# Memory products and first score units in banks of their own, scores' third batch moved, and spread-out operand splits in a fused attention and two-MLP kernel

**Profile.** How to read it: one execution, slowest core, us unless ns; L and a number is a source line. 1 busy time by engine, 2 the same in 40 slices (tenths; PEclk the granted TensorE clock), 3 DMA queues, 4 the chain that set the end, 5 groups by cost and what they waited for, 6 DMA issues and landing times.

```text
span 879.7 us, 14380 instructions
## 1 busy us (share of the span) xinstructions
PE 842.2 (96%) x5224; PEld 700.8 (80%) x5224; DVE 601.7 (68%) x1464; ACT 464.2 (53%) x958; POOL 38.2 (4%) x47
## 2 busy tenths in 40 slices
PE   5888899999999999999989899999999999999998
PEld 2555577777777777877778799999999999999997
DVE  5788876667777766347682677778666668766654
ACT  4677666565655654345443344566444446444443
POOL 1000000010000000021100000000000000000000
PEclk9999999999999999999999999999999999999999
DMA  5142111110111100100104211113111112311101
GB/s 192 44 148 75 43 38 33 43 43 20 39 43 43 44 16 15 48 1 1 48 25 136 80 48 36 38 48 120 49 48 49 49 49 71 98 40 35 47 1 73
DMA packets 62166, 46.56 MB, mean 53 GB/s; under 512 B 6544, under 2 KB 52624, under 8 KB 62096
## 3 DMA queue, kind: packets, MB, share of 16 engines
q1 hardware_dynamic: 62096, 45.64, 17.0%
HBM read 40.91 MB, written 4.72 MB: 52 GB/s over the span
## 4 chain that ended last, share of the span: by engine, by line
PE 90%; DVE 5%; issue 2%; DMA 1%; ACT 1%; SPq 1%; POOL 0%; DVEq 0%; ACTq 0%
PE m_bk L1333 10%; PE tt_bk L1449 9%; PE tt_bk L1451 9%; PE tt_bk L1450 9%; PE s_bk L1356 7%; PE tt_bk L1270 5%; PE s_bk L1222 4%; PE o_bk L1356 4%; PE o_bk L1278 4%; PE s_bk L1501 3%; PE s_bk L1500 3%; PE s_bk L1502 3%; PE s_bk L1250 2%; PE s_bk L1333 2%; PE m_bk L1501 2%
## 5 line engine op out<-in xcount | busy, mean ns | idle before, releaser
L1449 PE MATMUL tt_bk<-xc_hi,wc_hi 128*128 128x384 f32 x476 | 160.1, 336 | 4.3 <-DVE c_u L1089 4.3
L1451 PE MATMUL tt_bk<-xc_hi,wc_lo 128*128 128x384 f32 x476 | 160.2, 337 | 0.0
L1450 PE MATMUL tt_bk<-xc_lo,wc_hi 128*128 128x384 f32 x476 | 160.0, 336 | 0.0
L551 ACT ACTIVATE p_nat<-p_nat,negmax 128x512 f32<-128x512 f32 (+2 forms) x144 | 83.1, 578 | 74.9 <-DVE negmax L856 74.9
L1073 DVE TENSOR_TENSOR wc_lo<-wc_raw,wc_hi 128x768 fp32r<-128x768 f32 x72 | 78.3, 1088 | 30.8 <-ACT wc_hi L616 30.8
L1449 PEld LDWEIGHTS tt_bk<-xc_hi,wc_hi 128*128 128x128 f32 x476 | 89.5, 188 | 10.8 <-DVE c_u L1089 4.6
L1450 PEld LDWEIGHTS tt_bk<-xc_lo,wc_hi 128*128 128x128 f32 x476 | 89.5, 188 | 6.1
L1451 PEld LDWEIGHTS tt_bk<-xc_hi,wc_lo 128*128 128x128 f32 x476 | 89.5, 188 | 0.0
L856 DVE CUSTOM_DVE_ANT_0 p_nat<-s_bk,mask 128x512 f32<-128x512 f32 (+3 forms) x128 | 56.5, 488 | 26.9 <-PE s_bk L1222 26.7
L1270 PE MATMUL tt_bk<-ident,p_nat 128*128 128x128 f32 x400 | 56.8, 280 | 9.5 <-DVE memo L894 5.4
L616 ACT CAST wc_hi<-wc_raw 128x768 fp32r<-128x768 f32 x72 | 64.5, 945 | 1.8 <-DVE wc_raw L1067 1.8
(11 more groups left out here) (198 smaller groups left out, 1800.2 us busy)
## 6 DMA issues: line engine op xcount, KB each, us to landing
wc_raw<-in_moe_w_val SPq DMA_DIRECT2D x36, 256.0 KB, 3.0
wc_raw<-in_moe_w_gate SPq DMA_DIRECT2D x36, 256.0 KB, 3.4
qkT<-in_q SPq DMA_DIRECT2D x16, 288.0 KB, 2.9
qkT<-in_k SPq DMA_DIRECT2D x16, 288.0 KB, 3.2
v_raw<-in_v SPq DMA_DIRECT2D x16, 256.0 KB, 2.7
out<-o_sb SPq DMA_DIRECT2D x15, 256.0 KB, 2.2
w_raw<-in_moe_w_out SPq DMA_DIRECT2D x12, 256.0 KB, 4.5
xT<-in_moe_w_in SPq DMA_DIRECT2D x1, 2048.0 KB, 8.8
```

The lines of the kernel that those rows point to most:

```text
L551: nc.scalar.activation(p_tile(g, tile), p_tile(g, tile), ACT.Exp, bias=negmax[:, n:n + 1], scale=-1.0, accum_out=den[:, n:n + 1]).then_inc ...
L1449: mm(o, hi[:, k, c, :], xc_hi[:, j, c, :], start=start and c == 0, stop=False, skip_group_check=True)
L1450: mm(o, hi[:, k, c, :], xc_lo[:, j, c, :], start=False, stop=False, skip_group_check=True)
L1451: last = mm(o, lo[:, k, c, :], xc_hi[:, j, c, :], start=False, stop=c == 1, skip_group_check=True)
```

**Starting point.**

| | before |
|---|---|
| time, median of 3 (us) | 880.62 (878.45 to 880.78) |
| the profiled execution's own time (us) | 881.66 |
| its span (us) | 879.7 |
| TensorE matmul busy | 842.2 us, 96% |
| VectorE busy / ScalarE busy | 601.7 us, 68% / 464.2 us, 53% |
| chain that ended last | PE 90%, DVE 5%, issue 2% |

**Computes.**

```python
# q, k, v: (4, 8, 576, 64); M_prev: (4, 8, 64, 64); z_prev: (4, 8, 64); beta: (8,)
scores = where(causal, -1e9, scale * q @ k.T)
a = softmax(scores); local = a @ v
q_p = phi(q)                                   # where(q > 0, q, exp(q) - 1) + 1
mem_out = (q_p @ M_prev) / (q_p @ z_prev + 1e-6)
g = sigmoid(beta)
x = g * mem_out + (1 - g) * local              # to (2304, 512)
h = x @ w_in                                   # (512, 1024)
solu = h * softmax(h); ln = layer_norm(solu) * g_ln
x = ln @ w_out1                                # (1024, 512)
out = (sigmoid(x @ w_gate) * (x @ w_val)) @ w_out2   # (512, 1536) twice, (1536, 512)
```

**Change tried.**

- In steps 0 to 4 the memory products go to `m_bk` and no longer to `tt_bk`; the first two turns stand ahead of them, and the copies of those turns stand earlier in the lists of ScalarE and VectorE.
- Step 0's score units each have a bank or a part of one of their own (`t_bk`, `o_bk` and `m_bk` besides `s_bk`), so its batches have no waits on the row maxima, and step 1's first batch waits for two of them and not seven.
- In the steps with a tile the third batch of scores stands behind 18 input products and right ahead of turn 0, where it stood behind 12, with six more input products between it and turn 0.
- The low parts of `w_out` are split elsewhere on VectorE, and the first output products wait only for those that they need.
- In the stretch of tiles 12 to 17 the splits and sums for the second MLP stand between the pieces of each tile's softmax and layer norm, and begin earlier, where they stood in blocks behind them.
- The loads of weight blocks 4 and 5 are issued ahead of those of `w3` 2 to 11, and block 6 after four of them.

```diff
@@ -193,11 +193,15 @@
-        def s_tile(tile):
+        def s_tile(g, tile):
             if tile == TAIL_TILE:
-                return s_bk[:, 0:2, 0:HALF]
+                return (s_bk if g else m_bk)[:, 0:2, 0:HALF]
             u = [tile in unit for unit in UNITS].index(True)
             at = 0 if tile == UNITS[u][0] else keys(UNITS[u][0])
+            if g == 0 and u > 2:
+                return (t_bk[0], t_bk[1], o_bk)[u - 3][:, at:at + keys(tile)]
             return s_bk[:, BANK[u], at:at + keys(tile)]
@@ -206,9 +210,15 @@
-        def memory_part(n):
+        def memory_part(g, n):
             tiles = (MAIN, ST - MAIN)[n]
-            return t_bk[n][:, 0:tiles * 2 * VC].rearrange("p (i h c) -> p i h c", i=tiles, h=2)
+            if g < M0 - 1:
+                o = (m_bk[:, 1, :], m_bk[:, 0, P:512])[n]
+            else:
+                o = t_bk[n]
+            return o[:, 0:tiles * 2 * VC].rearrange("p (i h c) -> p i h c", i=tiles, h=2)
@@ -375,7 +385,7 @@
         W2_HI_MID, W2_HI_END = {4: (0, 1)}, {4: (2, 3, 4), 5: (5, 6, 7)}
-        W2_LO_MEM, W2_LO_PHI = {5: (2, 3, 4)}, {4: (0, 1), 5: (5, 6, 7)}
+        W2_LO_PHI, W2_LO_TILE = {4: (0, 1)}, {5: (2, 3, 4), 6: (5, 6, 7)}
@@ -470,12 +480,15 @@
             sp.wait_ge(h_ready, TILES)
-            for n in range(1, NR + 1):
+            for n in range(1, NR + 3):
                 load_wc(n)
             sp.wait_ge(yt_ready, TILES)
-            for f in range(2, FB2):
+            for f in range(2, 6):
                 load_w3(f)
-            for n in range(NR + 1, STEPS):
+            load_wc(NR + 3)
+            for f in range(6, FB2):
+                load_w3(f)
+            for n in range(NR + 4, STEPS):
                 load_wc(n)
@@ -708,6 +721,8 @@
                     keep_both(g - 2)
+                if g:
+                    keep_pt(g - 1, 0)
                 for n in range(2, 6):
@@ -715,7 +730,6 @@
                 if g:
-                    keep_pt(g - 1, 0)
                     keep_pt(g - 1, 2)
@@ -779,38 +793,40 @@
             moe_square(t + 1, True)
-            moe_y(t, True)
+            split_xc(0, B11)
             moe_x(t + 3, x_done(t + 3))
             moe_exp(t + 2)
+            split_xc(0, B21)
+            moe_y(t, True)
             moe_square(t + 2)
-            act.wait_ge(yt_ok, CT)
             for i in range(t + 1, TILES):
...
                 if i + 2 < TILES:
+                    if i == t + 1:
+                        split_xc(0, T2)
+                    elif i == t + 2:
+                        split_wc(0, 0)
+                    elif i == t + 3:
+                        split_w3(1)
                     moe_exp(i + 2, even)
+                    if i == t + 1:
+                        split_xc(0, T3)
+                    elif i == t + 2:
+                        split_w3(0)
                     moe_square(i + 2, even)
+                    if i == t + 1:
+                        split_xc(0, T1)
+                        split_xc(0, B22)
+                        split_xc(0, T4)
+                    elif i == t + 2:
+                        split_wc(0, 1)
                 else:
...
                 moe_y(i, True)
-                if i == t + 1:
-                    split_xc(0, B11)
-                    split_xc(0, B21)
-                    split_xc(0, T2)
-                elif i == t + 2:
-                    split_xc(0, T3)
-                    split_xc(0, T1)
-                    split_xc(0, B22)
-                    split_xc(0, T4)
-                elif i == t + 3:
-                    split_w3(0)
-                    split_wc(0, 0)
-                    split_wc(0, 1)
-                elif i == t + 4:
-                    split_w3(1)
             for n in range(2, STEPS):
@@ -853,7 +869,7 @@
                         m = mask_tail[:, :].rearrange("p (a n) -> p a n", a=2)
-                    last = nc.vector.tensor_tensor_reduce(out=to, in0=s_tile(tile), in1=m, scale=-SCALE, scalar=3.0e38,
+                    last = nc.vector.tensor_tensor_reduce(out=to, in0=s_tile(g, tile), in1=m, scale=-SCALE, scalar=3.0e38,
                                                           op0=ALU.add, op1=ALU.min, accum_out=negmax[:, c:c + 1])
@@ -882,7 +898,7 @@
                 tiles = part.stop - part.start
-                o = memory_part(n)
+                o = memory_part(g, n)
                 dve.wait_ge(mem_ready, 2 * g + n + 1)
@@ -967,6 +983,7 @@
                     normalize(g - 1, 2)
+                    keep_pt(g - 1, 1)
                 unit_max(g, 2)
@@ -974,9 +991,6 @@
                         split_w1(c)
-                    for f in W2_LO_MEM.get(g, ()):
-                        split_w2(f)
-                    keep_pt(g - 1, 1)
                 unit_max(g, 4)
@@ -1004,24 +1018,26 @@
                 scale_memory(g - 1, 1)
-                for f in W2_LO_MEM.get(g, ()):
-                    split_w2(f)
                 if g < PAIRS:
...
                 keep_pt(g - 1, 1)
+                if g in W2_LO_TILE:
+                    split_w2(W2_LO_TILE[g][0])
                 moe_max(t)
                 keep_pt(g - 1, 3)
+                if g in W2_LO_TILE:
+                    split_w2(W2_LO_TILE[g][1])
                 moe_rows(t)
                 moe_stats(t)
+                if g in W2_LO_TILE:
+                    split_w2(W2_LO_TILE[g][2])
                 if g < PAIRS:
...
                 moe_norm(t)
-                for f in W2_LO_PHI.get(g, ()):
-                    split_w2(f)
@@ -1162,47 +1178,54 @@
-            def rows_and_norm(i, even):
-                moe_rows(i, even, True)
-                moe_stats(i)
-                moe_var(i)
-                moe_norm(i, even)
-            rows_and_norm(t + 1, True)
+            dve.wait_ge(x_ok, 2 * PAIRS)
+            dve.wait_ge(yt_ok, 2 * CT)
+            add_x(0, T1)
+            moe_rows(t + 1, True, True)
+            moe_stats(t + 1)
+            add_x(0, T3)
+            moe_var(t + 1)
+            moe_norm(t + 1, True)
+            add_x(0, T2)
+            add_x(0, T4)
             moe_max(t + 2)
-            rows_and_norm(t + 2, False)
+            low_xc(0, B11)
+            moe_rows(t + 2, False, True)
+            moe_stats(t + 2)
+            low_xc(0, B21)
+            moe_var(t + 2)
+            moe_norm(t + 2, False)
             for i in range(t + 1, TILES):
...
                     moe_max(i + 2, even)
-                    rows_and_norm(i + 2, even)
+                    if i == t + 1:
+                        low_xc(0, T2)
+                    elif i == t + 2:
+                        low_xc(0, T4)
+                    elif i == t + 3:
+                        low_w3(0)
+                    elif i == t + 4:
+                        low_w3(1)
+                    moe_rows(i + 2, even, True)
+                    moe_stats(i + 2)
+                    if i == t + 1:
+                        low_xc(0, T3)
+                    elif i == t + 2:
+                        add_w(0)
+                    elif i == t + 3:
+                        low_wc(0, 0)
+                    moe_var(i + 2)
+                    moe_norm(i + 2, even)
+                    if i == t + 1:
+                        low_xc(0, T1)
+                        low_xc(0, B22)
+                    elif i == t + 3:
+                        low_wc(0, 1)
                 else:
                     pair_step(i + 2 - TILES)
-                if i == t + 1:
-                    dve.wait_ge(yt_ok, 2 * CT)
-                    dve.wait_ge(x_ok, 2 * PAIRS)
-                    add_x(0, T1)
-                    add_x(0, T3)
-                    add_x(0, T2)
-                    add_x(0, T4)
-                elif i == t + 2:
-                    low_xc(0, B11)
-                    low_xc(0, B21)
-                    low_xc(0, T2)
-                    low_xc(0, T3)
-                elif i == t + 3:
-                    add_w(0)
-                    low_xc(0, T1)
-                    low_xc(0, B22)
-                    low_xc(0, T4)
-                elif i == t + 4:
-                    low_w3(0)
-                    low_wc(0, 0)
-                    low_wc(0, 1)
-                elif i == t + 5:
-                    low_w3(1)
             moe_store_x(TILES - 1)
@@ -1219,7 +1242,7 @@
                     a = i * P + c * D
-                    last = mm(s_tile(tile)[c * D:c * D + D, :], qkT[r, g % 2, 0, a:a + D], qkT[r, g % 2, 1, 0:keys(tile)],
+                    last = mm(s_tile(g, tile)[c * D:c * D + D, :], qkT[r, g % 2, 0, a:a + D], qkT[r, g % 2, 1, 0:keys(tile)],
                               start=True, stop=True, skip_group_check=True)
@@ -1228,7 +1251,9 @@
                     pe.wait_ge(k_in, 16 * g + 16)
-                    wait(pe, max_ok, NU * g)
+                    wait(pe, max_ok, NU * g if g > 1 else 2 * g)
+                elif g == 0:
+                    pass
                 elif n == 1:
@@ -1243,7 +1268,7 @@
                 else:
-                    o = s_tile(TAIL_TILE)
```

(21 more changed lines are left out.)

**After the run.** New time over old: 0.9931, so faster.

| | before | changed |
|---|---|---|
| median (us) | 880.7 (878.45 to 881.54, 4 runs) | 874.34 (872.75 to 875.58, 4 runs) |
| ratio | | 0.9931, interval 0.9903 to 0.9958 |
| the profiled execution's own time (us) | 881.66 | 875.58 |
| its span (us) | 879.7 | 873.6 |
| TensorE / VectorE / ScalarE busy (us) | 842.2 / 601.7 / 464.2 | 835.4 / 603.3 / 462.9 |

The kernel is 6.4 us, 0.7%, faster. The same points of TensorE's work in both traces show where the time came from and where it went; start times are in us.

The account below looks back on a forecast made before the run. TensorE, 96% busy, was taken to bound the kernel. From 880.6 us, less 8 (first five steps), less 7 (second MLP's start), plus 5 (moved batch) gave 870.6; predicted 870.5 us, in 8 of 10 cases 862 to 877.

Parts of the forecast that it names:

- the start of the second MLP: At the second MLP's start: a 4.3 us wait, lowered clock and some idle time go through load order and splits; 7 us off.
- the first five steps: In the first five steps: TensorE's idling because its banks come free late is reduced; 8 us off.
- the moved batch: In steps with a tile: scores and copy move 1.4 us later, turn 2 waits about 0.65 us; eleven steps lose 5 us.
- the saving: In steps with a tile: one return less from scores to input products saves perhaps 0.15 us.
- waits for memo: In the first five steps: 5.4 us in all, most hidden by turns ahead of the memory products, in another bank.
- VectorE's load as a floor: In the first five steps: VectorE, 25.4 us busy of 30, sets a floor not far below.
- the clock behind it: Behind the 4.3 us wait at the second MLP's start: lowered clock, 0.94 for 20 us; about 1 us goes.
- earlier splits: Between 430 and 450 us: splits done earlier take perhaps 2 us of the 3 us idle.
- The way to end slower: Stall after moved scores twice as long, 15 us over eleven steps, and splits eating the second MLP's 7 us: about 884 us.

**Why the prediction was right, and which of its terms were off.**

The forecast was faster, 870.5 us within 862 to 877; measured were 874.34 us against 880.7, ratio 0.9931 (0.9903 to 0.9958). Two of the three mechanisms were as forecast: the wait at the start of the second MLP that the order of the loads takes away, and the stall that the moved scores bring. That of the first five steps was not. The forecast took waits off there, and the waits stayed at 18 us; the gain is a faster pace of the matmuls, so that this term came out near its size was luck. The outcome is the sum of about 6 us gained in the first five steps and almost 9 around the start of the second MLP (with both parts of it undone and the batch back the kernel took 0.9933 of before, with neither undone 0.9833), less 8 lost to the moved batch of scores.

- The moved batch: I forecast a loss of 5 us, from a wait of 0.65 us in each of eleven steps less a saving of 0.15 us for one return fewer from scores to input products. The main error of the sum is here. The edit alone, made on the kernel before, cost 8.1 us (889.73 us, ratio 1.0092), and taking it out of the changed kernel brought 867.33 us. The cause is the one named, ScalarE's copy that frees the bank of turn 2: it follows the moved scores by 2.84 us, as before, while turn 2 is due 1.4 us earlier relative to them. I counted the whole 0.8 us from the copy's end (211.32) to turn 2 (212.13) as spare, but a turn starts 0.15 us after such an end at the earliest, so 0.67 us were spare and the wait is 0.75 us by the starts of the instructions. And the saving does not show: a step grew by 0.74 us. With that copy ahead of a relu of 0.67 us the step fell from 24.91 to 24.34 us, and with the batch moved by three products instead of six to 24.26 us, where 24.18 is the length before.
- The first five steps: I forecast 8 us, by taking the waits for memo (the scaled memory read-out) and half of those for the row maxima off, with only VectorE's load as a floor. The part alone gave 5.9 us (875.99 us, ratio 0.9933), and not by that path. The waits for memo went, 5.4 us, but those for the row maxima did not get less (5.7 us before, 6.5 after), and those for ScalarE's copies of turned blocks rose: turn 4 waits for the copy of turn 2, and behind four exponentials and the splits that copy came so late that TensorE stood 2.04, 1.09, 1.09 and 2.32 us. All in all TensorE waited 18.3 us up to step 5 before and 18.0 after, while its busy time for the same matmuls fell from 58.76 to 53.38 us. With step 0's scores in banks of their own the matmuls reach their faster pace at about 10 us, in the kernel before at about 31 us, and no term of the forecast was for this. With step 0's old banks the kernel took 879.21 us, 4 us more than the changed kernel beside it, with nearly the same sum of waits (18.1 and 17.8 us); that leaves about 2 us for the turns and the memory products. An earlier copy of turn 2 gave 2.4 us back.
- The start of the second MLP: I forecast 7 us, 4.3 for the wait behind the loads of `w3` (the second MLP's output weights), 1 for the clock behind it and 2 from earlier splits. From the first product of the second MLP to the end the trace shows 6.0 us, and up to there 1.5 us from the end of the attention steps. The 6.0 are the wait and the clock: 4.3 us, and an estimate of 1.6 us from a granted clock of 0.98 and 0.94 in two stretches of 20 us (470 to 510 us), which is 1.00 in both after the change. The old order of loads cost 5 us (880.63 us, ratio 0.9987) and brought a wait of 4.07 us back, while VectorE stood 7.55 us for the weight block. The splits alone are worth about 1 us and not 2, because the 5.6 us of waits that they take away are paid for with 5.0 us of waits for ScalarE's copy of the first MLP's output; with that copy ahead of the last splits 3.2 us came back.
- The way to end slower, a stall twice as long and tiles delayed by splits, had the right places in it, but its 884 us does not follow from its parts: 10 us more of stall and 7 us of gain lost on top of 870.6 make 887.6. The stall was 1.15 times what I worked out and not 2, and the delay of the tiles was real but smaller than what the splits saved.

What stays open. First, how the gain of the splits and that of the loads divide exactly. With both undone and the batch back the kernel took 0.9933 of before, with neither undone 0.9833, so together they are worth 8.8 us, while undone one at a time from the changed kernel they cost 5 and about 1. Each of these ratios is uncertain by 1.0 to 1.4 us to either side, so most of the 2.5 us in between can be that. Second, what the later low splits of `w_out` do: no run had them alone. Third, why a slow stretch of the clock falls where it does: kernels with the same first five steps began step 5 between 68.6 and 71.4 us in their profiles.

**What to carry to other kernels.**

Moving producer work later in a saturated engine's list is free only up to the slack between the last copy that it releases and the first instruction that needs that copy. Here the slack was 0.67 us: three products (0.69 us) were almost free, six cost 0.74 us in each step, though in the kernel before TensorE had shown no wait for that copy from 110 to 350 us. Before placing work between the pieces of a chain, follow each in-order list to the copy that the critical engine needs next, and put that copy first. And when a wait names a small vector operation, look at what that engine stood for before it: 4.3 us of TensorE's waiting for a sum were VectorE's 7.7 us of waiting for a load that had been queued behind ten others. Last, do not read a gain as waits removed before comparing both the waits and the busy time of the same instructions: here the waits of the first five steps were 18 us with and without the change, and 5.4 of the 6.0 us came out of the busy time.

**What the runs showed of the hardware.**

In the first 30 us the pace of TensorE differed with how its work was broken up. In the kernel before, whose first batches stand apart by 0.93, 0.97 and 0.63 us, eight score matmuls still take 1.99 us at 15.85, sixteen shorter ones 1.98 us at 18.72, and eight take 1.09 us only at 33.05. In the changed kernel, where step 0's scores follow one another without a gap from 4.66 us on, the sixteen take 1.09 us at 13.84, right behind a wait of 2.55 us. With nothing but step 0's old banks put back they take 1.99 us at 18.30, and the faster pace is first seen at 23.63 us (eight matmuls of 64x256 in 0.66 us, where they took 1.13 at 10.41). So the banks are what brought the faster pace forward; that the gaps between the batches held it back is argued, as no run changed the gaps by themselves. These are TensorE's two levels, 1.2 and 2.4 GHz, by the lengths; yet the granted clock of the windows reads 1.00 over 12 to 25 us in the kernel before, so at the start of a program the lengths of equal instructions tell more than that column. The Trainium skill (TensorE: Matmul & The Clock Gate, What's actually happening) states that the default is the throttled level and that activity releases it; the trace agrees.

A single wait of 2.04 or 2.32 us, after a stretch in which TensorE was 4.8 us busy of 9, or 4.7 of 7, was followed by a granted clock of 0.64 and 0.62 over 4.5 us. With those waits cut to 0.44 us the clock read 1.00 there, though in that kernel it read 0.81 over the 9 us before the first. The wait alone does not decide it: of nine profiles with the same first five steps, five show the two slow stretches behind these two waits, and in two (867.33 and 866.68 us, the batch wholly or half back) the same waits were followed by 1.00, with one slow stretch from 12 to 18 us instead. Step 5 began at 68.76 and 68.62 us in those two and at 71.1 to 71.4 in the five. Such a difference between single profiles is not the work of an edit.

Starting to start, a wait was worth more than its idle time: 0.75 us for 0.59 us in brackets, and 0.18 us where no idle time was listed at all.
